# Per-head scaling of v by attention sums: from one VectorE operation to eight ScalarE operations

## The diff under test

The products of v with its sums (own term) and of the neighbour's v with its sums (neighbour term) move from VectorE, one operation of 128x384 each, to ScalarE, eight operations of 128x48 each with the sum of the head as the scale. It holds for all tiles. VectorE keeps the sums and the addition of the own term, which becomes a step of its own, placed after the next slot. In the first duo both own sums are formed first, and then both are added.

```diff
+            def scale_heads(out, values, sums):
+
+                for hd in range(H):
+                    last = nc.scalar.activation(out[:, hd, :], values[:, hd, :], ACT.Copy, scale=sums[:, hd:hd + 1])
+                return last
+
+            def scale_neighbours(a, duo, j):
...
+                b = 2 * duo + j
+                after(act, v_prev_in[j], a, 16 * DUOS, 16 * (duo + 1))
+                after(act, prev_summed, a, B, b + 1)
+                if not isinstance(a, int) or a:
+                    after(act, xt_full, a, KC, KC)
+                elif duo:
+                    act.wait_ge(wt_lo, XN_PIECES)
+                scale_heads(xn[:, b, :].rearrange("p (h d) -> p h d", d=D), v_prev[j], diag_prev).then_inc(prev_term, 1)
+
+            def scale_own(a, duo, j):
...
+                b = 2 * duo + j
+                after(act, v_in[j], a, 16 * DUOS, 16 * (duo + 1))
+                after(act, diag_done, a, B, b + 1)
+                scale_heads(prod[j], vL[j], diag[:, j, :]).then_inc(v_used, 1)
...
@@ ScalarE, duo_steps
                             take_top_scores(a, duo, j)
                             copy_r_left(a, duo, j)
                         slot(2 * level + j)
+                    if level in NEIGHBOURS_AT:
+                        scale_neighbours(a, duo, NEIGHBOURS_AT.index(level))
                 if first_duo(a, duo):
+                    scale_own(a, duo, 0)
+                    scale_own(a, duo, 1)
                     squares(a, duo, 0)
                     squares(a, duo, 1)
...
                 k_back(a, duo, 0)
                 k_back(a, duo, 1)
+                scale_own(a, duo, 0)
                 slot(TAIL_AT)
                 squares(a, duo, 0)
                 normalise(a, duo, 0)
+                scale_own(a, duo, 1)
                 slot(TAIL_AT + 1)
...
@@ VectorE, neighbour_term
                 nc.vector.tensor_reduce(diag_prev[:, :], prod_prev[:, :, :], axis=AX.X, op=ALU.add
                                         ).then_inc(prev_summed, 1)
+                if scaled_by_act(a):
+                    return
...
@@ VectorE, own_term
-                after(dve, v_in[j], a, 16 * DUOS, 16 * (duo + 1))
-                after(dve, diag_done, a, B, b + 1)
-                times_sums(prod[j][:, :, :], vL[j][:, :, :], diag[:, j, :]).then_inc(v_used, 1)
+                if not scaled_by_act(a):
...
+            def own_add(a, duo, j):
+
+                b = 2 * duo + j
                 after(dve, prev_term, a, B, b + 1)
                 after(dve, v_used, a, B, b + 1)
                 tt(xn_heads(b), xn_heads(b), prod[j][:, :, :], ALU.add).then_inc(own_added, 1)
...
@@ VectorE, duo_steps
                 if first_duo(a, duo):
                     own_term(a, duo, 0)
                     own_term(a, duo, 1)
+                    own_add(a, duo, 0)
+                    own_add(a, duo, 1)
                     add_y(a, duo, 0)
                     add_y(a, duo, 1)
...
                 own_term(a, duo, 0)
                 slot(TAIL_AT)
+                own_add(a, duo, 0)
                 add_y(a, duo, 0)
                 decay_state(a, duo, 0)
                 add_to_state(a, duo, 0)
                 own_term(a, duo, 1)
                 slot(TAIL_AT + 1)
+                own_add(a, duo, 1)
                 add_y(a, duo, 1)
```

More of the change, by code:

```diff
@@ L373, in run_tile_0, with scaled_by_act @@
             end(0)
+        def scaled_by_act(a):
+            return True
         def first_duo(a, duo):
@@ L1144, in own_term @@
                                         ).then_inc(diag_done, 1)
-                after(dve, v_in[j], a, 16 * DUOS, 16 * (duo + 1))
-                after(dve, diag_done, a, B, b + 1)
-                times_sums(prod[j][:, :, :], vL[j][:, :, :], diag[:, j, :]).then_inc(v_used, 1)
+                if not scaled_by_act(a):
+                    after(dve, v_in[j], a, 16 * DUOS, 16 * (duo + 1))
+                    after(dve, diag_done, a, B, b + 1)
+                    times_sums(prod[j][:, :, :], vL[j][:, :, :], diag[:, j, :]).then_inc(v_used, 1)
+            def own_add(a, duo, j):
+                b = 2 * duo + j
                 after(dve, prev_term, a, B, b + 1)
```

## The program it belongs to

```python
for t in range(S):
    cur = np.einsum('bhd,bhe->bhde', u[None] * kt, vt)
    y[:, :, t] = np.einsum('bhd,bhde->bhe', rt, state + cur)
    state = wt[:, :, :, None] * state + np.einsum('bhd,bhe->bhde', kt, vt)
# y as tokens x (heads * channels) is the x of the first block
rms = np.sqrt(np.mean(x * x, axis=-1, keepdims=True) + 1e-06)
xn = x / rms * rms_g
g = xn @ w_gate
silu = g * (1.0 / (1.0 + np.exp(-g)))
x1 = silu * (xn @ w_val) @ w_out
h = np.maximum(np.maximum(x1 @ w1, x1 @ w2), x1 @ w3)
return h @ w_out2
```

## The kernel as it stood

| | before |
|---|---|
| median of 3 runs | 1002.23 us (1002.2 to 1002.49) |
| profiled execution, its time | 1002.52 us |
| its span | 1000.7 us |
| TensorE (PE) busy | 984.6 us, 98% |
| VectorE (DVE) busy | 544.6 us, 54%, 873 instructions |
| ScalarE (ACT) busy | 295.2 us, 29%, 587 instructions |
| GpSimd (POOL) busy | 410.2 us, 41%, 410 instructions |
| granted TensorE clock | 1.0 |

### Its profile

The page is one execution under the profiler, slowest core; times in us unless marked ns, Lnnn a source line. Parts: engine busy times, 40 slices in busy tenths (PEclk is TensorE's granted clock), DMA queues, the critical chain, the costliest instruction groups (busy, mean ns, idle before and its releaser), DMA issues.

```text
span 1000.7 us, 15536 instructions
## 1 busy us (share of the span) xinstructions
PE 984.6 (98%) x5636; PEld 853.8 (85%) x5636; DVE 544.6 (54%) x873; ACT 295.2 (29%) x587; POOL 410.2 (41%) x410
## 2 busy tenths in 40 slices
PE   8899999999999999999999999999999999999998
PEld 5799999988888888888888888888888888888887
DVE  6886889766757677666757566233331212222221
ACT  3534233332241413332241314333321212121211
POOL 8554567464535565464545554222121111111111
PEclk9999999999999999999999999999999999999999
DMA  7624032131120303031120400312201010101000
GB/s 225 216 85 143 21 108 82 47 104 54 53 76 28 119 13 108 20 103 56 50 78 24 135 1 5 95 64 80 79 12 52 21 42 21 42 21 42 25 6 32
DMA packets 35360, 64.75 MB, mean 65 GB/s; under 512 B 4832, under 2 KB 19552, under 8 KB 35296
## 3 DMA queue, kind: packets, MB, share of 16 engines
q1 hardware_dynamic: 29104, 51.59, 16.1%
q10 hardware_dynamic: 6192, 12.32, 4.1%
HBM read 54.46 MB, written 9.44 MB: 64 GB/s over the span
## 4 chain that ended last, share of the span: by engine, by line
PE 92%; DVE 3%; DMA 2%; POOL 1%; issue 1%; ACT 1%; SPq 0%; DVEq 0%; ACTq 0%; POOLq 0%
PE ps_gv L520 12%; PE ps_gv L522 12%; PE ps_gv L521 12%; PE ps_sc L541 11%; PE ps_acc L520 8%; PE ps_acc L522 8%; PE ps_acc L521 8%; PE ps_desk L567 4%; PE ps_sc L522 3%; PE ps_sc L521 3%; PE ps_sc L520 3%; PE ps_desk L562 2%; PE ps_sc L592 1%; PE ps_desk L521 1%; PE ps_desk L522 1%
## 5 line engine op out<-in xcount | busy, mean ns | idle before, releaser
L1339 POOL TENSOR_TENSOR kT<-kT,wT 128x256 f32<-128x256 f32 x164 | 170.9, 1042 | 143.9 <-PE ps_sc L541 109.6
L541 PEld LDWEIGHTS ps_sc<-rB,kT 128*96 128x96 f32 (+4 forms) x1152 | 141.6, 176 | 17.3 <-DVE rB L1084 4.2
L541 PE MATMUL ps_sc<-rB,kT 128*96 128x128 f32 (+4 forms) x1152 | 149.6, 273 | 5.4 <-DVE A L1108 1.9
L1438 POOL TENSOR_TENSOR h_lo<-h2f,h_hi 128x512 fp32r<-128x512 f32 x36 | 46.2, 1284 | 246.0 <-ACT h_hi L1032 246.0
L1312 POOL TENSOR_TENSOR h_lo<-act_h,h_hi 128x512 fp32r<-128x512 f32 (+1 forms) x83 | 103.5, 1247 | 100.5 <-ACT h_hi L818 97.9
L1084 DVE TENSOR_TENSOR rB<-rB,wT 128x512 f32<-128x512 f32 x144 | 117.4, 823 | 43.4 <-PE ps_sc L541 39.5
L1056 DVE TENSOR_TENSOR act_h<-act_h,ps_gv 128x512 f32<-128x512 f32 (+1 forms) x84 | 51.2, 610 | 114.2 <-PE ps_gv L522 112.1
L814 ACT ACTIVATE act_h<-ps_gv 128x512 f32<-128x512 f32 (+1 forms) x84 | 45.0, 536 | 189.4 <-PE ps_gv L522 188.7
L520 PE MATMUL ps_acc<-h_hi,wo_hi 128*128 128x512 f32 (+1 forms) x252 | 96.0, 381 | 1.6 <-POOL h_lo L1312 1.4
L520 PE MATMUL ps_gv<-x_hi,wg_hi 128*128 128x512 f32 (+1 forms) x252 | 95.9, 380 | 1.3 <-DVE x_lo L1200 1.3
L520 PE MATMUL ps_gv<-x_hi,wv_hi 128*128 128x512 f32 (+1 forms) x252 | 95.6, 380 | 0.5 <-DVE act_h L1056 0.5
(11 more groups left out here) (160 smaller groups left out, 1911.3 us busy)
## 6 DMA issues: line engine op xcount, KB each, us to landing
kT<-in_k_channels SPq DMA_DIRECT2D x24, 256.0 KB, 3.7
wT<-in_w_channels SPq DMA_DIRECT2D x24, 256.0 KB, 4.1
rB<-in_r_channels SPq DMA_DIRECT2D x44, 128.0 KB, 2.7
kL<-in_k_tokens SPq DMA_DIRECT2D x24, 192.0 KB, 2.4
rL<-in_r_tokens SPq DMA_DIRECT2D x24, 192.0 KB, 2.5
vL<-in_v_tokens SPq DMA_DIRECT2D x24, 192.0 KB, 2.4
x_scratch<-x1s SPq DMA_DIRECT2D x6, 768.0 KB, 4.0
xn<-x_scratch SPq DMA_DIRECT2D x6, 768.0 KB, 4.3
```

The source lines that it names most:

```text
L541: last = mm(ps_sc[lefts, j, q * T:(q + 1) * T], kT[2 * duo + j][:, q, lefts], rights, start=True, stop=True)
L1339: tt(half(kT[b][:, :, :], h, 0), half(kT[b][:, :, :], h, 0), block_decay(b, h, 1), ALU.mult).then_inc(k_scaled, 1)
L1438: tt(h2_lo[:, f, :], h2f[:, f % 2, :], h2_hi[:, f, :].bitcast(F32), ALU.subtract).then_inc(h2_lo_done, 1)
```

## On the chip

New time over old: 1.0142, so slower.

| | after | before |
|---|---|---|
| median of 4 runs each | 1016.3 us (1014.97 to 1018.25) | 1002.22 us (1001.85 to 1002.49) |
| ratio | 1.0142, 95% interval 1.0125 to 1.016 | |
| profiled execution, its time | 1018.25 us | 1002.52 us |
| its span | 1016.5 us | 1000.7 us |
| TensorE busy | 992.2 us, 5636 instructions | 984.6 us, 5636 |

The kernel became 14 us slower, and the profiled execution is the slowest of the four. VectorE lost 48 us of work and ScalarE gained 87 us. TensorE did the same instructions in 7.6 us more, and stood idle for 8.2 us more.

What follows compares the result with a forecast made beforehand. TensorE was taken to bound the middle tiles, leaving no gain there. A first-pair loss of 3 to 3.5 us, with unsized small stalls and a little relief, led to 1005.2 us as likeliest, range 1002.3 to 1009.0.

Steps and rivals of the forecast that it cites:

- The direction: Whole kernel: slower was given a chance of 0.66, within 0.2% 0.28, faster by over 0.2% 0.06.
- That TensorE is saturated in the middle of the run, so that nothing is gained there: Middle tile: TensorE busy all 120 of 120 us, so no gain; a cost only where ScalarE becomes late for TensorE.
- The price of the small operations: ScalarE, all tiles: 0.24 us for 48 columns, 1.9 us for eight operations, 3.8 for a pair of sets.
- The estimate of 92 us for all: Whole kernel: the added small operations were to take 92 us of ScalarE's time in all.
- The chain of the first pair of batches: First pair of batches: last addition of y at 39.5 instead of 36.78 us, 2.7 later; 3 to 3.5 us expected there.
- small stalls in the first two tiles: First two tiles: small stalls expected besides the first pair's delay, with no size given.
- The relief: First two tiles: freer VectorE, some 34 us less work, was to ease the stalls a little; no size given.

## Afterwards

### Why the prediction was wrong

The direction was right. The size was not: 3 us were forecast, with 1009 us as the upper end, and the kernel took 1016.3 us, 14 us more than before.

**The main cause.** In the first two tiles ScalarE is occupied for 1.9 us at a time by eight small operations, four sets in each pair of batches, and behind them in its list stand copies that TensorE needs within that time. All of the loss is made there: in the profiled executions the kernel is 16.1 us late behind the second tile, and 15.9 behind the sixth. Changed only from the third tile on, with 58 us more work on ScalarE than before, the kernel was level with the one before (ratio 1.0005, interval 0.9995 to 1.0014). With one operation of 0.62 us in place of eight at the same places and behind the same waits, 1.42% of loss shrank to 0.33%. With the neighbour's sets moved behind the copies of the next step, the same 384 operations cost 1.01%.

**That TensorE is saturated in the middle of the run, so that nothing is gained there** held. It was busy for 120 of 120 us before and after, while VectorE had 7.7 us less to do and ScalarE 15.9 us more. A step between two score products takes 2.95 us there, at full width; in tile 1 it takes 1.95 us, about as long as one set, and TensorE waited 0.56 and 0.65 us there for score copies that stood behind a set. That the longer step is what spares the later tiles is read from these rows and was not tested.

**The price of the small operations** held: 0.24 us for each was estimated from an operation of one column (203 ns) and one of 512 columns (0.59 us), and eight took 1.91 us. The estimate of 92 us for all was right too (46.1 and 45.7 us). The Trainium skill, "ScalarE: Activation LUTs", section "What ACT_TABLE_LOAD costs", gives 186 ns and 0.833 ns a column, 93 ns more for an operand read through a pointer, and an overlap of 93 ns between neighbours. For 48 columns and one such operand that is 319 ns, an estimate by that page, and the trace has 321 ns; and eight in 1.91 us, with the last one's 321 ns taken off, start 227 ns apart, where the page's figures give 226.

**The chain of the first pair of batches** was the right mechanism, and its sum was nearly right. From the neighbour's sums over the two sets of own terms to the last addition of y, 2.7 us were counted and a weight copy named (0.83 us in the trace); the addition came 3.7 us later. The first gate product came 4.5 us later, since the score copies in the middle of this chain were late for TensorE as well: it waited 2.49 us, and then did the second half of its attention products at half clock (16 of them in 3.61 us in place of 1.95). So it came to the transpose of the second normalised x only at 44.41 us, when that x had been ready since 43.25. That the copies stand on the way to TensorE, and not only in the sum of ScalarE's time, had been left out.

**The step that failed** is the one without a sum: "small stalls in the first two tiles, and a little relief by the freer VectorE against them" was set to about zero. The rest of tile 0 lost 5.3 us and tile 1 6.3 us, 11.6 us of the 16.1 us that the profiled execution is behind at the end of tile 1. One such stall could have been priced from the profile before:

```profile
75.70 0.74 POOL L1312 TENSOR_TENSOR h_lo<-act_h,h_hi 128x256 fp32r<-128x256 f32 x1 [0.38 <-ACT h_hi L818]
...
78.24 0.28 PE L520 MATMUL ps_acc<-h_hi,wo_hi 128*128 128x256 f32 x1
```

There, in tile 0, GpSimd had the low part h_lo of one piece of the hidden layer ready at 76.44 us, and TensorE took it up at 78.24: 1.8 us of room, behind a copy on ScalarE that now had the sums to wait for and a block of 1.9 us ahead of it. In the kernel after, that copy had its input at 78.47 us and stood behind the scaling until 83.61, and TensorE stood still from 82.91 to 84.95. In tile 1 TensorE's idle time rose from 2.5 to 6.7 us, in waits of under 1 us each.

**The relief did not come.** VectorE had 48 us less to do, but TensorE's waits for it hardly shrank: those for its score copies were 1.9 us in all before and 2.4 after, and all that the profile puts down to VectorE 7.0 before and 6.1 after. The freed time turned into a new wait, of VectorE for ScalarE: 51.1 us ahead of the addition of the own term, 22 times. The product that VectorE did at once in 0.7 us now takes a trip to ScalarE.

**The clock** makes the account of the profiled run: of 15.8 us more span, 7.6 are the same products done more slowly and 8.2 are idle time. The granted clock of 4 us stretches fell to between 0.50 and 0.88 at the three waits of over 2 us that the kernel before does not have (at 33.80, 84.95 and 109.56 us), and was 1.00 elsewhere. With idle products ahead of these places the other products took back 5.8 us of the 7.6, but the idle products were 4.0 us longer than the waits that they filled, and the kernel still took 1015.96 us. How much of the 14 us a steady clock alone would give back stays open; the 8.2 us of idle time are waits and not slower products.

What also stays open: the neighbour's sets alone cost 1.07% and the own sets alone 0.77%, together more than the 1.42% of the whole change, and which of the delays they share was not followed through tile 1.

### What to carry to other kernels

Moving work to an engine that is 70% idle costs nothing only where the engine's list has room at that very place: price each block by what stands right behind it in the list and when the bottleneck needs that, and do so for each stage, above all for the first tiles with their shorter steps. One wide operation split into eight small ones holds the engine three times as long (1.9 us against 0.62), and three quarters of the loss went with the length, though the waits for the operands stayed. A remark such as "small stalls" in a forecast is a term without a number; here it was three quarters of the result.

### What the runs showed of the hardware

In the kernel after, TensorE's granted clock fell behind waits of 2 to 2.5 us amid lighter work, and in the first duo not at once. Stretches of 4 us (length, busy us of PE, PEld, DVE, ACT, POOL; clock, DMA):

```profile
28.00:32.00 4.00, 2.28 (x19) 1.84 (x17) 2.72 (x5) 3.47 (x12) 3.66 (x7) 1.00 0.98 327
32.00:36.00 4.00, 2.20 (x16) 2.20 (x16) 0.17 (x1) 3.98 (x15) 1.48 (x3) 0.88 0.63 232
36.00:40.00 4.00, 4.00 (x20) 4.00 (x20) 1.69 (x4) 2.84 (x13) 0.00 (x0) 0.50 0.24 66
40.00:44.00 4.00, 4.00 (x18) 3.23 (x17) 4.00 (x5) 2.50 (x8) 3.20 (x4) 0.77 0.23 68
```

TensorE is busy for 2.28 and 2.20 of 4 us, and the clock is at 0.50, the lower level of 1.2 GHz, in the stretch after that, in which TensorE is busy throughout. The Trainium skill, "TensorE: Matmul & The Clock Gate", section "What's actually happening", says that the slow clock is the default state and that activity lifts it; the trace agrees, with 0.50 behind the wait and 1.00 again from 44 us on. Not every such stretch was followed by a slow one: the kernel before, which idles too in its first duo (2.56 of 4 us busy from 28 to 32, 2.73 from 40 to 44), stays at 1.00 in its profiled execution, while with the own term alone on ScalarE the clock fell behind two shorter waits (1.7 and 1.3 us, 0.67 from 44 to 48). So no rule for the fall comes out of these rows. The runs of the kernel after spread over 3.3 us, and their times follow their mean clock (1014.97 us at 0.997, 1018.25 us at 0.993). The kernel before has this too: of its 21 runs timed beside the experiments, four had a mean clock of 0.996 or 0.997 and took 1004.41 to 1004.74 us, and ten had 1.0 and took 1002.15 to 1003.07.
